# Down projection in thirds of a tile with last tiles shared by two chunks, and a separate program for the last chunk

## What was changed

The down projection's parts are thirds of a tile (four blocks, 12 matmuls of 512 columns). Of each pair of chunks the first has four tiles and the second five: the last tile holds the last 64 rows of both chunks, kept side by side in `a32`, and is stored in two pieces. Beside attention the first chunk's 12 parts and the second's 15 are put at other windows, some of them expert windows. The windows of the last chunk become a program of their own on each engine: nine weight slots (four more over attention's buffers, free when attention is done), expert j+1's first product ahead of expert j's second with the hidden results in two banks, the down projection of the chunk before spread over the waits in parts, its results in two banks of the attention, and half of its `al` parts on VectorE.

```diff
+THIRDS = 3
+PF = FC // THIRDS
 XS = 64
 XT = TOK // XS - 1
...
-KD = 2 * NT
+PAIR_TILES = 2 * NT - 1
 QW = S + D
...
 RING = 5
+TAIL_RING = RING + 4
...
 W_ADD, W_X, W_GATE = W_LATE + 2, W_LATE + 3, W_LATE + 6
-DOWN_AT = (2, 3, 4, 5, W_LATE, W_LATE + 1, W_LATE + 2, W_LATE + 3, W_LATE + 4, W_LATE + 5)
-HI_AT = (0, 1) + DOWN_AT[:-2]
+DOWN_AT = ((2, 3, 4, 5, W_EXP + 4, W_EXP + 12, W_LATE, W_LATE + 1, W_LATE + 2, W_LATE + 3, W_LATE + 4, W_LATE + 5),
+           (2, 3, 4, 5, W_EXP + 2, W_EXP + 5, W_EXP + 8, W_EXP + 11, W_EXP + 14, W_LATE, W_LATE + 1, W_LATE + 2, W_LATE + 3, W_LATE + 4, W_LATE + 5))
...
+def down_tiles(m):
+    return NT - 1 + m % 2
+def tile0(m):
+    return m // 2 * PAIR_TILES + m % 2 * (NT - 1)
+def part0(m):
+    return THIRDS * tile0(m)
+def column0(m):
+    return 0 if m % 2 else LAST
+def stores(n):
+    return 16 * (n + n // PAIR_TILES)
+def downs_at(m, w):
+    return [k for k, at in enumerate(DOWN_AT[m % 2]) if at == w]
+def splits_at(m, w):
+    return [k for k, at in enumerate((0, 1) + DOWN_AT[m % 2][:-2]) if at == w]
...
         wol = sb("wol", [P, FC, DM], F32R)
-        a32 = sb("a32", [P, FC, TOK])
+        a32 = sb("a32", [P, FC, TOK + LAST])
         with ExitStack() as r:
...
-        al = [sb(f"al{i}", [P, HFC, P], F32R) for i in range(2)]
+        ah = [sb(f"ah{i}", [P, PF, P], F32R) for i in range(2)]
+        al = [sb(f"al{i}", [P, PF, P], F32R) for i in range(2)]
         osb = sb("osb", [P, DM])
         with ExitStack() as r:
...
+        eb = [sb(f"e{i}", [P, HW]) for i in range(RING - 1)] + [e4] + more
         with ExitStack() as r:
             xTr = [sb(f"xTr{i}", [P, DC, P], F32, r) for i in range(2)]
...
+        TAIL_H = (pA, psTU[:, 0, :])
+        TAIL_O = (psS[:, 0, :], psS[:, 1, :])
...
+        TAIL_ORDER = [(0, 0)] + [u for j in range(NE) for u in ((j + 1, 0), (j, 1)) if u[0] < NE]
+        TAIL_LOADS = [4 * j + 2 * second + r for j, second in TAIL_ORDER for r in range(2)]
...
+            def tail_w(m, i):
+                q, k = sems[m], TAIL_LOADS[i]
+                j, r = k // 4, k % 2
+                if i >= TAIL_RING:
+                    used(q, TAIL_LOADS[i - TAIL_RING])
+                src = first_half(w1e[j], r) if k % 4 < 2 else second_half(w2e[j], r)
+                sp.dma_start(half(i % TAIL_RING), src).then_inc(q["e_w"][i % TAIL_RING], 16)
...
+            def tail():
+                m = CH - 1
+                sp.wait_ge(a_ready, UNITS * m)
+                for i in range(RING):
+                    tail_w(m, i)
+                sp.wait_ge(out_ready, N)
+                for i in range(RING, TAIL_RING):
+                    tail_w(m, i)
+                store(m - 1, 0)
+                sp.wait_ge(scattered, 16 * NT * (m + 1))
+                tokens(m, 0)
+                tokens(m, 1)
+                store(m - 1, 1)
+                for i in range(TAIL_RING, 4 * NE):
+                    if i in (TAIL_RING, TAIL_RING + 4):
+                        tokens(m, 2 + (i - TAIL_RING) // 4)
+                    tail_w(m, i)
+                late_experts(m)
+                store(m - 1, 2)
+                gv(m, 0)
+                gv(m, 1)
+                store(m - 1, 3)
+                for fc in range(2, FC):
+                    gv(m, fc)
+                for t in range(down_tiles(m)):
+                    store(m, t)
+                sp.wait_ge(out_st, stores(tile0(CH)))
             head(0)
...
             def alo(m, k):
-                n, t, s = KD * m + k, k // 2, k % 2
+                n, t, s = part0(m) + k, k // THIRDS, k % THIRDS
+                col = column0(m) + t * P
                 pool.wait_ge(a_hi, n + 1)
-                nc.gpsimd.tensor_tensor(al[s][:, :, 0:rows(t)], a32[:, s * HFC:(s + 1) * HFC, t * P:t * P + rows(t)], ah[s][:, :, 0:rows(t)],
-                                        ALU.subtract).then_inc(a_lo, 1)
+                nc.gpsimd.tensor_tensor(al[n % 2][:, :, :], a32[:, s * PF:(s + 1) * PF, col:col + P], ah[n % 2][:, :, :], ALU.subtract).then_inc(a_lo, 1)
...
+            def tail():
+                m = CH - 1
+                for k in range(4):
+                    alo(m - 1, k)
+                scatter(m, range(NT))
+                pool.wait_ge(a_lo, part0(m - 1) + 7)
+                alo(m - 1, 7)
+                alo(m - 1, 8)
+                gather(m, range(NT))
+                pool.wait_ge(a_lo, part0(m))
+                for k in range(THIRDS * down_tiles(m)):
+                    alo(m, k)
+            for c in range(CH):
                 for w in range(WIN):
-                    if c < CH:
-                        n = c * WIN + w
-                        g, step = n // VT * 2 + 2 + (n % VT > MID), (n - 1) % VT % MID
-                        mask(n)
-                        if g < HEADS and n % VT and step == 2:
-                            q_rest(g)
...
                     act.wait_ge(a_ready, UNITS * (m + 1))
                 wait(act, o_ready, n - 1)
                 wait(act, a_lo, n - 1)
-                nc.scalar.activation(ah[s][:, :, 0:rows(t)], a32[:, s * HFC:(s + 1) * HFC, t * P:t * P + rows(t)], ACT.Copy).then_inc(a_hi, 1)
-            def keep_out(m, t, banks=1):
-                n = NT * m + t
-                act.wait_ge(o_ready, 2 * n + 2)
-                wait(act, out_st, n * 16)
-                nc.scalar.activation(osb[0:rows(t), :], (pD, pB)[t % banks][0:rows(t), :], ACT.Copy).then_inc(o_copied, 1)
+                nc.scalar.activation(ah[n % 2][:, :, :], a32[:, s * PF:(s + 1) * PF, col:col + P], ACT.Copy).then_inc(a_hi, 1)
+            def keep_out(m, t, banks=(pD,)):
+                n = tile0(m) + t
+                act.wait_ge(o_ready, THIRDS * (n + 1))
+                wait(act, out_st, stores(n))
+                nc.scalar.activation(osb[:, :], banks[t % len(banks)][:, :], ACT.Copy).then_inc(o_copied, 1)
...
+            def tail():
+                m = CH - 1
+                copy_out(N - 1)
+                ahi(m - 1, 0)
+                ahi(m - 1, 1)
+                for t in range(NT):
+                    router_tile(m, t)
+                router_exp(m)
+                ahi(m - 1, 2)
+                ahi(m - 1, 3)
+                keep_out(m - 1, 0, TAIL_O)
+                for k in range(4, 8):
+                    ahi(m - 1, k)
+                keep_out(m - 1, 1, TAIL_O)
+                copy_tokens(m, 0)
+                ahi(m - 1, 8)
+                relu(m, 0)
+                for j in range(NE):
+                    if j % 2 == 0 and j + 2 < NE:
+                        copy_tokens(m, j // 2 + 1)
+                    if j + 1 < NE:
+                        relu(m, j + 1, TAIL_H[(j + 1) % 2])
+                    keep_y(m, j, j // 2, j % 2)
+                late_experts(m)
+                ahi(m - 1, 9)
+                keep_out(m - 1, 2, TAIL_O)
+                ahi(m - 1, 10)
+                ahi(m - 1, 11)
+                for t in range(3):
+                    x_hi(m, t)
+                for t in range(3, NT):
+                    x_hi(m, t)
+                keep_out(m - 1, 3, TAIL_O)
+                for u in range(UNITS):
+                    tanh_unit(m, u)
+                ahi(m, 0)
+                ahi(m, 1)
+                for k in range(THIRDS * down_tiles(m)):
+                    if k + 2 < THIRDS * down_tiles(m):
+                        ahi(m, k + 2)
+                    if k % THIRDS == THIRDS - 1:
+                        keep_out(m, k // THIRDS, TAIL_O)
...
+            def alo(m, k):
+                n, t, s = part0(m) + k, k // THIRDS, k % THIRDS
+                col = column0(m) + t * P
+                dve.wait_ge(a_hi, n + 1)
+                dve.wait_ge(a_lo, n)
+                nc.vector.tensor_tensor(al[n % 2][:, :, :], a32[:, s * PF:(s + 1) * PF, col:col + P], ah[n % 2][:, :, :], ALU.subtract).then_inc(a_lo, 1)
+            def tail():
+                m = CH - 1
+                for part in range(4):
+                    silu(m - 1, units_at(WIN - 1), part)
+                normalise(m, HP - 1)
+                assign(m)
+                place(m)
+                tabulate(m)
+                for k in (4, 5, 6, 9, 10, 11):
+                    alo(m - 1, k)
+                for t in range(NT):
+                    add_experts(m, t)
+                for t in range(NT):
+                    x_lo(m, t)
+                for u in range(UNITS + 1):
+                    if u < UNITS:
+                        gate_unit(m, u)
+                    if u:
+                        value_unit(m, u - 1)
...
+            def down(m, k, fs, banks=(pD,)):
+                n, t, s = part0(m) + k, k // THIRDS, k % THIRDS
+                if 0 in fs:
                     if s == 0:
-                        wait(pe, o_copied, NT * m + t + 1 - banks)
+                        wait(pe, o_copied, tile0(m) + t + 1 - len(banks))
                     if k == 0:
                         pe.wait_ge(a_ready, UNITS * (m + 1))
                     pe.wait_ge(a_lo, n + 1)
```

(124 more changed lines are left out.)

63 lines of the change are left out of this document (30 added, 33 removed).

## What the kernel has to compute

```python
scores = scale * q @ k.T                       # (4, 8, 576, 576), head width 64
kth = 32nd largest score of each row
attn = softmax(where(scores >= kth, scores, -1e9))
x = (attn @ v) as (2304, 512)                  # 4 batches x 576 tokens
for tokens with x @ w_skip > 0:                # expert e = argmax(x @ w_gate_moe)
    x += gate * (relu(x @ w1[e]) @ w2[e])      # 8 experts, w1 512x1024, w2 1024x512
out = (silu(x @ w_gate) * (x @ w_val)) @ w_out # 512 -> 1536 -> 512
```

## Where the time went without the edit

| what | value |
|---|---|
| time, median of 3 runs (lowest to highest) | 1355.27 us (1353.46 to 1360.8) |
| profiled execution: its own time, span | 1357.01 us, 1355.2 us |
| TensorE matmul busy | 1171.8 us, 86% of the span |
| VectorE, GpSimd, ScalarE busy | 65%, 52%, 41% |
| chain that ended last, TensorE's share | 65% |
| granted TensorE clock, mean | 0.915 of full |
| expert weight loads | 132 of 1024 KB, 9.3 us median from issue to landing |
| last chunk without attention beside it | from about 1077 us to the end |

### Its profile

One profiled execution on the slowest core, in us unless ns is written; L12 is line 12 of the kernel. 1 busy time (PEld: TensorE's weight loads), 2 busy tenths in 40 slices (PEclk: granted clock), 3 DMA queues, 4 the chain that ended last, 5 costly groups with the idle time before them and its releaser, 6 DMA issues.

```text
span 1355.2 us, 32397 instructions
## 1 busy us (share of the span) xinstructions
PE 1171.8 (86%) x13132; PEld 1009.9 (75%) x13132; DVE 883.8 (65%) x1845; ACT 558.0 (41%) x1116; POOL 700.8 (52%) x459
## 2 busy tenths in 40 slices
PE   5575667699889998999899998999999987789989
PEld 4464556577679986787689986777799866668986
DVE  8999897987797689777376689778667220012210
ACT  5556564455453345455343354555532211111111
POOL 5988885777673347666463348666632140030012
PEclk9867666699989988999899998999999989999989
DMA  5643436299644362999334362997224459934411
GB/s 161 233 143 122 134 104 246 96 385 389 242 143 144 125 215 70 331 355 349 128 134 144 125 214 74 372 381 249 95 98 148 140 182 385 390 119 156 163 56 35
DMA packets 127199, 263.41 MB, mean 194 GB/s; under 512 B 8823, under 2 KB 25591, under 8 KB 126784
## 3 DMA queue, kind: packets, MB, share of 16 engines
q1 hardware_dynamic: 118240, 245.35, 51.2%
q0 software_dynamic: 3520, 11.52, 2.5%
q10 hardware_dynamic: 5280, 4.33, 1.0%
HBM read 233.27 MB, written 31.07 MB: 195 GB/s over the span
## 4 chain that ended last, share of the span: by engine, by line
PE 65%; POOL 10%; issue 9%; DVE 5%; DMA 5%; ACT 4%; ACTq 1%; SPq 0%; POOLq 0%; DVEq 0%
PE pA L1061 8%; PE pC L1073 8%; PE psTU L982 5%; PE psTU L998 4%; DMA e<-in_w 3%; PE psS L973 3%; PE pD L1140 3%; PE pD L1142 3%; PE pD L1141 3%; POOL sc L486 3%; POOL ex L488 2%; PE pC L1124 2%; PE psS L974 2%; PE pD L1124 2%; PE pC L1126 2%
## 5 line engine op out<-in xcount | busy, mean ns | idle before, releaser
L486 POOL TENSOR_SCALAR sc<-sc,m 128x576 f32<-128x576 f32 x144 | 250.2, 1737 | 225.2 <-DVE m L772 159.4
L772 DVE MAX8 m<-wk 128x8 f32<-128x576 f32 x432 | 310.0, 745 | 0.1
L781 DVE MATCH_REPLACE8 wk<-m,wk 128x576 f32<-128x576 f32 x288 | 213.8, 742 | 0.0
L488 POOL TENSOR_TENSOR ex<-sc,ex 128x576 f32<-128x576 f32 x144 | 205.1, 1425 | 12.0
L982 PE MATMUL psTU<-cs,ex 128*128 128x128 f32 x720 | 131.9, 316 | 61.4 <-POOL ex L488 51.9
L772 DVE MAX8 m<-sc 128x8 f32<-128x576 f32 x144 | 108.7, 755 | 83.5 <-ACT sc L563 82.9
L982 PEld LDWEIGHTS psTU<-cs,ex 128*128 128x128 f32 x720 | 102.1, 162 | 81.2 <-POOL ex L488 61.1
L574 ACT ACTIVATE pT<-psTU 128x640 f32<-128x640 f32 x144 | 101.6, 706 | 125.5 <-PE psTU L982 124.8
L563 ACT ACTIVATE sc<-psS 128x576 f32<-128x576 f32 x144 | 93.7, 650 | 142.5 <-POOL ex L488 77.7
L520 POOL TENSOR_TENSOR al<-a,ah 128x768 fp32r<-128x768 f32 (+1 forms) x40 | 67.3, 1683 | 161.5 <-ACT ah L676 161.3
L998 PE MATMUL psTU<-vb,pT 128*64 128x65 f32 x2560 | 115.0, 243 | 37.0 <-ACT pT L574 33.3
(11 more groups left out here) (148 smaller groups left out, 2440.5 us busy)
## 6 DMA issues: line engine op xcount, KB each, us to landing
e<-in_w SPq DMA_DIRECT2D x132, 1024.0 KB, 9.3
wh<-wh_scratch SPq DMA_DIRECT2D x48, 512.0 KB, 3.7
wl<-wl_scratch SPq DMA_DIRECT2D x48, 512.0 KB, 4.7
rq<-in_qx SPq DMA_DIRECT2D x32, 320.0 KB, 4.1
rk<-in_kx SPq DMA_DIRECT2D x32, 288.0 KB, 3.9
wh_scratch<-wh SPq DMA_DIRECT2D x12, 512.0 KB, 2.7
wl_scratch<-wl SPq DMA_DIRECT2D x12, 512.0 KB, 4.2
vb<-in_vx SPq DMA_DIRECT2D x16, 325.0 KB, 3.5
```

Source lines behind the costliest of these rows:

```text
L486: nc.gpsimd.tensor_scalar(sc[n % SB][:, :], sc[n % SB][:, :], m8[n % SB][:, TOPK - 1:TOPK], None, ALU.is_ge).then_inc(mask_ready, 1)
L488: nc.gpsimd.tensor_tensor(ex[n % 2][:, 0:S], sc[n % SB][:, :], ex[n % 2][:, 0:S], ALU.mult).then_inc(probs_ready, 1)
L772: nc.vector.max(m8[n % SB][:, 8 * r:8 * r + 8], (wk[n % 2] if r else sc[n % SB])[:, :]).then_inc(done, 1)
L781: nc.vector.match_replace(out=wk[n % 2][:, :], in_to_replace=m8[n % SB][:, 8 * r:8 * r + 8], in_values=(wk[n % 2] if r else sc[n % SB])[:, ...
```

## On the chip

The kernel now needs 1.2% less time.

The changed kernel takes 1340.45 us (median of 4 runs, 1339.19 to 1343.81) against 1354.37 us for the kernel before in the same comparison: a ratio of 0.9882, with a 95% interval of 0.9848 to 0.9917. That is 14 us less, where the prediction had 26 us less. The profiled execution has a span of 1337.3 us.

What follows compares the result with a forecast made beforehand. It took TensorE to bound the kernel beside attention, and expert weights, the chain to the first gated unit and TensorE in turn in the last chunk; 7 + 12 + 6 + 1 = 26 us less gives 1329 us, range 1317 to 1341.

Steps and rivals of the forecast that it cites:

- three terms: Last chunk: 12 us less from weight slots and overlap, 6 us before the first gated unit, 1 us from the first split.
- The weight slots: Last chunk's experts: four more slots fill the transfer hole, 10.8 us less; overlapping the experts trims about 1 us.
- The stretch from the last weights to the first gated unit: Last chunk, 34 us: GpSimd's two splits leave the gathers, fewer down matmuls precede the transposes; about 6 us less.
- One tile less beside the third chunk's attention: Third chunk's windows, where TensorE is full: one tile of 36 matmuls, 7.8 us, goes; about 7 us less.
- the parts that stay beside attention: Beside attention, 27 thirds where there were 20 halves: no cost entered in the 26 us sum.
- The rival that the prediction named: Beside attention: 27 thirds each wait 1.8 us for GpSimd, 49 us, time about 1378 us; slower by over 0.5%: chance 0.03.
- The units and the last down projection: End of the last chunk: units and five last tiles stay, first split a third shorter; 1 us less.

## Review

### Why the prediction was right on the side and half short on the size

**The main cause.** The kernel is 14 us faster because its last chunk, which runs without attention beside it, takes 24.5 us less (278.5 to 254.0 us), while the part beside attention gives some of that back: the second chunk's down projection, put in 15 thirds of which five stand in expert windows, makes the fourth chunk's attention 6 to 9 us longer. That the time of 1340.45 us still lies in the predicted range, just under its upper end of 1341 us, is in part luck: two errors worked against each other. The last chunk gave 5.5 us more than its three terms (12, 6 and 1 us), and attention, where 7 us were to be gained, ended 6.6 us later.

**The weight slots, predicted at 12 us less with the overlap of the experts: right, and by the slots.** The stage from the first expert matmul to the last weights took 84.4 us before and 71.6 us after, with the transfers at 358 and 360 GB/s. With five slots put back alone it took 83.3 us, and the kernel 1348.45 us. With the overlap alone taken away it took 73.8 us, and with it 73.3 and 74.2 us in two other traces, so no gain of the overlap shows, and the four loads made in the pause while tokens are routed are worth 9 to 12 us. The step left out a price: the stage ahead of the experts is 28.6 us with five slots and 31.7 to 36.5 us in four traces with nine. About 3 us of this is not the clock, since the granted clock was 1.00 in the traces of 28.6 and 31.7 us alike: the chain of the second waits 5.46 us for the last of GpSimd's scatters to land, and that of the first goes through TensorE's down matmuls instead. The scatters of this stage take 2.4 us from issue to landing in the kernel before (median), and 4.0 and 5.5 us in two traces with nine slots, where weights move at 388 GB/s at that time. "DMA: Bandwidth & Descriptors" of the Trainium skill, section "Queues, rings and completion order", says that each DMA engine takes turns between the queues that have work for it. The later landing agrees with it; no run here separates it from other causes. In the changed kernel's trace this stage took 33.5 us, and the granted clock was 0.85 in it.

**The stretch from the last weights to the first gated unit, predicted at 6 us less, because GpSimd's two splits leave the gathers and fewer down matmuls stand there: 10.3 us less, and by the second cause.** With three splits put back on GpSimd, one of them between the gathers, the stretch was 23.5 us, against 24.0 us without and 34.3 us in the kernel before (32.8 us in another trace of the old code). What shrank is the down matmuls kept for this stretch, since more of the down projection is done ahead of the experts: 108 before and 60 after, which is 10.4 us less at 0.217 us each, and TensorE was busy for 31.52 us in it before, and for 18.91 us after. Before, three halves of 18 matmuls (3.9 us each) stood between the gathers and the first unit; after, two thirds of 2.6 us. This is read from the traces; no run changed the number of these matmuls alone.

**One tile less beside the third chunk's attention, predicted at 7 us less: at most about 1 us.** Windows 1 to 28 there take 212.0, 206.5, 206.9 and 211.0 us in four traces of the changed code (mean 209.1) and 212.7 and 207.4 us in two of the old code (mean 210.1). Most of that spread is window 2 (10.4 to 15.3 us); without it the means are 196.6 and 196.9 us. The step priced the tile at its full matmul time because TensorE is busy for 137.17 of 146 us in a stretch of the kernel before. But a mean over a stretch hides which windows are full. The expert windows are (78.24 of 80.0 us in the fourth chunk), and two thirds, 5.2 us of matmuls, were moved into this chunk's: windows 9 to 21 took 83.9 and 81.7 us in the two traces of the old code and 89.9 to 92.1 us in the four. Windows 22 to 28 lost 7.8 us of matmuls and gave back 5 to 6 us.

**The step that failed: the parts that stay beside attention, now thirds at other windows, were taken to cost nothing, unless each waited for GpSimd.** The prediction counted what the change removes and not where the rest was moved. In the fourth chunk, which has five tiles before and after, expert windows went from 80.0 to 95.3 us for 51 matmuls (11.1 us), and the other windows gave back 9.4 us, so windows 1 to 28 went from 193.9 to 199.8 us. Putting this one chunk's down projection in thirds at these windows in the kernel before, with no other change, made the same windows 202.6 us and the kernel 5.5 us slower (1363.09 against 1357.54 us). The loss comes with the thirds at these windows, then, and not with the shared tiles or the layout. That the windows grow where the matmuls arrive speaks for their place; but no run moves halves instead of thirds, so what the finer parts cost by themselves is not shown. With all thirds kept out of the expert windows, three in two windows, each of the three stretches held as many of these matmuls as with the old halves, and together they took 209.0 us instead of 193.9 us, the kernel 1347.83 us; so the place of the matmuls alone does not explain every loss. The rival that the prediction named, waits of 1.8 us for GpSimd at each of 27 thirds, did not come about: in the changed kernel's expert windows TensorE was busy for 91.24 of 95.3 us, and its one long wait for a split beside the fourth chunk's attention, 4.9 us, was there before with 4.0 us. With three thirds in two windows one more appeared, of 3.8 us.

**The units and the last down projection, predicted at 0 and 1 us less: +0.6 and -2.9 us.** In the last stage TensorE's count is the same 180 matmuls. The kernel before had a granted clock of 0.93 there and the changed one 0.98: at the start of this stage before, TensorE idled for 3.5 us while the first split was made and its matmuls then came 0.43 us apart, at a granted clock of 0.50 (1.2 GHz); after, the first split is shorter, TensorE idled for 2.8 us and they came 0.23 us apart from the second matmul on, at 2.4 GHz. A second trace of the old code and four more of the new one show the same.

What stays open: how much of the 6 to 9 us lost beside attention is the place and how much the finer parts, and how many could be had back by another placing, since the one placing tried lost more; and what makes the scatters land later with nine slots.

### What to carry to other kernels

Before work is moved to other places of a schedule, read the limiting engine's busy time in each place where it leaves and each where it arrives: work that arrives in a full window costs its whole time or more (here 15.3 us for 11.1 us of matmuls), and work that leaves a window with gaps can return less than it took (1.9 us for 3.0 us). Buffers that let loads run through a pause in which nothing else uses the memory are priced by bytes over the measured rate, and the estimate of 10.8 us came out at 9 to 12 us. Where a chain of small steps ends a stage, look at what stands between its last step and the next stage on the busiest engine; taking a step off an engine that has slack there gained nothing.

### What was not expected of the hardware

The same program text beside attention ended at 1079.3, 1080.0, 1083.3 and 1086.0 us in four traces, with much of the spread in window 2 of the third and fourth chunks (10.4 to 14.7 us in the third), so a single trace cannot price a change of 3 us there. With window 2 left out, windows 1 to 28 agree within 1.2 us in both chunks. And a weight load's time to landing hardly tells its price when loads queue: the four additional loads of the last chunk in the first round landed 15.3 us after issue (median), the five ahead of them after 10.8 us, while the transfers stayed at about 388 GB/s.
